# Moving the loads of B to SyncE's queue, a blocked layout of x, and more filler matmuls in the front of an FFT convolution with two dense layers

**Profile.** How to read it: one execution, slowest core, us unless ns; L and a number is a source line. 1 busy time by engine, 2 the same in 40 slices (tenths; PEclk the granted TensorE clock), 3 DMA queues, 4 the chain that set the end, 5 groups by cost and what they waited for, 6 DMA issues and landing times.

```text
span 2462.3 us, 31862 instructions
## 1 busy us (share of the span) xinstructions
PE 2425.8 (99%) x11494; PEld 2005.9 (81%) x11494; DVE 1385.9 (56%) x2385; ACT 1089.6 (44%) x2162; POOL 67.6 (3%) x134
## 2 busy tenths in 40 slices
PE   7799999999999999999999999999999999999999
PEld 4588888888888888888888888888888888888888
DVE  2467766677656765666554555455455545554554
ACT  4466656566556665555442333233333333333323
POOL 0200000000000000000000000000000000000000
PEclk9799999999999999999999999999999999999999
DMA  9552433233333332110100000000010001000000
GB/s 247 182 152 90 128 94 112 85 113 102 112 94 105 103 96 84 38 31 23 38 25 24 18 18 21 31 18 18 18 35 18 18 18 34 18 18 18 18 22 14
DMA packets 96461, 150.63 MB, mean 61 GB/s; under 512 B 9904, under 2 KB 59536, under 8 KB 96016
## 3 DMA queue, kind: packets, MB, share of 16 engines
q1 hardware_dynamic: 82672, 129.32, 16.9%
q0 software_dynamic: 13632, 19.27, 3.2%
HBM read 98.74 MB, written 49.81 MB: 60 GB/s over the span
## 4 chain that ended last, share of the span: by engine, by line
PE 96%; DMA 2%; ACT 1%; issue 1%; DVE 0%; POOL 0%; SPq 0%; ACTq 0%; POOLq 0%; DVEq 0%
PE psum L1169 26%; PE psum L1171 26%; PE psum L1170 26%; PE psum L1347 11%; PE psum L1349 5%; PE psum L1272 1%; DMA B_scratch<-b_out 1%; PE psum L1274 1%; PE psum L1181 1%; DMA filt0a<-filt 1%; DMA A_scratch<-a_out 0%; DMA b_in<-B_scratch 0%; PE psum L1224 0%; DMA w<-w_full 0%; POOL b_in L672 0%
## 5 line engine op out<-in xcount | busy, mean ns | idle before, releaser
L1064 DVE TENSOR_TENSOR act_out<-psum,act_out 128x512 f32<-128x512 f32 (+1 forms) x288 | 196.0, 681 | 564.9 <-ACT act_out L832 562.8
L832 ACT ACTIVATE act_out<-psum 128x512 f32<-128x512 f32 (+1 forms) x288 | 169.7, 589 | 773.9 <-PE psum L1171 773.9
L1041 DVE SCALAR_TENSOR_TENSOR prod<-psum,act_out 128x512 f32<-128x512 f32 (+1 forms) x384 | 260.9, 679 | 403.4 <-ACT act_out L804 402.9
L939 DVE TENSOR_TENSOR g_lo<-prod,g_hi 128x512 fp32r<-128x512 f32 (+1 forms) x672 | 450.5, 670 | 1.2 <-ACT g_hi L707 1.0
L1171 PE MATMUL psum<-z_hi,m_lo 128*128 128x512 f32 (+1 forms) x1152 | 448.3, 389 | 0.0
L1169 PE MATMUL psum<-z_hi,m_hi 128*128 128x512 f32 (+1 forms) x1152 | 447.5, 388 | 0.3 <-issue 0.3
L1170 PE MATMUL psum<-z_lo,m_hi 128*128 128x512 f32 (+1 forms) x1152 | 447.1, 388 | 0.0
L804 ACT ACTIVATE act_out<-psum 128x512 f32<-128x512 f32 (+1 forms) x384 | 226.1, 589 | 465.9 <-PE psum L1171 464.9
L707 ACT ACTIVATE g_hi<-prod 128x512 fp32r<-128x512 f32 (+1 forms) x672 | 413.1, 615 | 0.9 <-DVE prod L1075 0.9
L1347 PE MATMUL psum<-m_out,g_hi 128*128 128x512 f32 x1128 | 407.2, 394 | 1.0 <-DVE z_raw L1054 0.6
L1349 PE MATMUL psum<-m_out,g_lo 128*128 128x256 f32 x1128 | 315.9, 280 | 0.0
(11 more groups left out here) (86 smaller groups left out, 2533.8 us busy)
## 6 DMA issues: line engine op xcount, KB each, us to landing
filt_in<-filt SPq DMA_DIRECT2D x36, 512.0 KB, 4.0
out<-o_out SPq DMA_DIRECT2D x47, 256.0 KB, 2.4
z_scratch<-z_raw SPq DMA_DIRECT2D x23, 512.0 KB, 2.9
z_in<-z_scratch SPq DMA_DIRECT2D x23, 512.0 KB, 3.9
b_in<-B_scratch SPq DMA_DIRECT2D x122, 96.0 KB, 2.8
B_scratch<-b_out SPq DMA_DIRECT2D x38, 256.0 KB, 2.2
A_scratch<-a_out SPq DMA_DIRECT2D x50, 192.0 KB, 2.0
x_in<-x SPq DMA_DIRECT2D x48, 192.0 KB, 2.7
```

The source lines that it names most:

```text
L832: nc.scalar.activation(act_out[n % 2][:, 0:w], psum[:, 2 * (n % 2), 0:w], ACT.Sigmoid)\
L939: return nc.vector.tensor_tensor(dst, full, as_f32(hi), ALU.subtract)
L1041: nc.vector.scalar_tensor_tensor(out=prod[n % 2][:, 0:w], in0=psum[:, n % 3, 0:w], scalar=0.0, in1=act_out[n % 2][:, 0:w], op0=ALU.max, op ...
L1064: nc.vector.tensor_tensor(act_out[n % 2][:, 0:w], psum[:, 2 * (n % 2), 0:w], act_out[n % 2][:, 0:w], ALU.mult).then_inc(swish_done, 1)
```

**Timings so far.**

| what | value |
| --- | --- |
| measured, median of 3 | 2462.64 us (2460.39 to 2464.99) |
| the profiled execution | 2464.06 us |
| its span | 2462.3 us |
| TensorE busy | 2425.8 us (99%) |
| VectorE, ScalarE, GpSimd busy | 1385.9, 1089.6, 67.6 us |
| mean granted TensorE clock | 0.992 |
| data moved | 150.63 MB |
| chain that ended last | TensorE 96%, DMA 2%, ScalarE 1%, issue 1% |

**Computes.**

```python
def _attn_ref(x, filt_r, filt_i):            # x: 4 x 3008 x 256
    X = np.fft.rfft(x, axis=1)
    return np.fft.irfft(X * (filt_r + 1j * filt_i)[None], n=x.shape[1], axis=1)

def _moe_ref(x, w_in, w_out):                # 12032 tokens, 256 -> 2048 -> 256
    r = np.maximum(x @ w_in, 0.0)
    return (r * r) @ w_out

def _moe2_ref(x, w_gate, w_val, w_out):      # 256 -> 1536 (twice) -> 256
    g = x @ w_gate
    return (g / (1 + np.exp(-g)) * (x @ w_val)) @ w_out

# out = _moe2_ref(_moe_ref(_attn_ref(x)))
```

**Change tried.** The loads of B of the first batch are issued by SyncE and no longer by GpSimd, behind the first weight pieces; SyncE then waits until the last of them has landed before it issues the other weight pieces. x and the table of s1 are laid out on the host in blocks of two groups (for x 384 KB in one run). The first filter piece is loaded behind the A stores. The first call of `keep_busy` has 9 fillers instead of 4. The splits of the first layer's weights come one step later each, with the counts that wait for them. Nothing in s2_0 or s3_0 is changed.

```diff
-    w1_full = w1.transpose(2, 0, 1, 3)
+    w1_full = w1.reshape(PGS // 2, 2, PAIR, QP, ROWS).transpose(0, 3, 1, 2, 4)
...
-            return 1 if k == 0 else 3 * k + 2
+            return 1 if k == 0 else 3 * k + 1
...
-            return n + 2 + max(0, (n - 1) // 2)
+            return n + 2 + n // 2
...
-                lo, hi = PAIR * CUTS[k], PAIR * CUTS[k + 1]
-                sp.dma_start(x0[:, lo:hi, :], x_rows[0, :, lo:hi, :]).then_inc(x0_loaded[k], 16)
+                lo, hi = CUTS[k], CUTS[k + 1]
+                i = PAIR * (lo % 2)
+                sp.dma_start(x0[:, PAIR * lo:PAIR * hi, :], x[0, lo // 2, :, i:i + PAIR * (hi - lo), :])\
+                  .then_inc(x0_loaded[k], 16)
...
-                sp.dma_start(w1_0[:, lo:hi, :, :], w1_full[:, lo:hi, :, :]).then_inc(w1_0_loaded[k], 16)
+                i = lo % 2
+                sp.dma_start(w1_0[:, lo:hi, :, :], w1_full[lo // 2, :, i:i + hi - lo, :, :])\
+                  .then_inc(w1_0_loaded[k], 16)
...
+            def load_b0(n):
+                for u in (2 * n, 2 * n + 1):
+                    sp.wait_ge(b0_stored[u % 4], 16 * (u // 4 + 1))
+                for k in range(PAIR):
+                    sp.dma_start(b0_in[16 * n + k:16 * (n + 1):PAIR, :, :],
+                                 b_rows(0, k)[8 * n:8 * (n + 1), 0:PAIR * G0, :]).then_inc(b0_loaded, 16)
...
-                sp.dma_start(x_in[j % 4][:, :, :], x_rows[b + 1, :, PAIR * i:PAIR * (i + 1), :])\
+                sp.dma_start(x_in[j % 4][:, :, :], x[b + 1, i // 2, :, PAIR * (i % 2):PAIR * (i % 2 + 1), :])\
...
-            load_filter0(0)
             for n in range(len(A_CUTS) - 1):
                 store_a0(n)
+            load_filter0(0)
...
-            for u in (UPS - 2, UPS - 1):
-                store_last_b0(u)
+            for n in range(UPS // 2 - 2):
+                load_b0(n)
+            store_last_b0(UPS - 2)
+            load_b0(UPS // 2 - 2)
+            store_last_b0(UPS - 1)
             load_last_b0()
+            sp.wait_ge(b0_last_loaded, 16 * PAIR)
             for k in range(1, 4):
                 load_w_in(k)
                 load_w_out(k)
...
             for u in range(UPS - 2):
                 store_b0(u)
-                if u % 2 == 0 and u:
-                    load_b0(u // 2 - 1)
-            load_b0(UPS // 2 - 2)
             pool.dma_start(w23[:, :, :, :], w23_table).then_inc(consts_in, 16)
...
-                if n % 4 == 1 and n // 4 + 1 < W_IN // 2:
+                if n % 4 == 2 and n // 4 + 1 < W_IN // 2:
                     high_w_in(n // 4 + 1)
-                if n % 2 == 0 and n // 2 + 2 < M1_PIECES - W_IN:
-                    high_w_out(n // 2 + 2)
+                if n % 2 == 1 and 2 <= n // 2 + 1 < M1_PIECES - W_IN:
+                    high_w_out(n // 2 + 1)
...
-            keep_busy(4)
+            keep_busy(9)
...
+    x = np.pad(inputs["x"].reshape(b, Q, NP, d), ((0, 0), (0, QP - Q), (0, 0), (0, 0)))
+    x = x.reshape(b, QP, PGS // 2, 2 * PAIR, d).transpose(0, 2, 1, 3, 4)
```

More of the change, by code:

```diff
@@ L114, in build @@
           out):
-    B, S, D = x.shape[0], N1 * N2, x.shape[2]
+    B, S, D = x.shape[0], N1 * N2, x.shape[4]
     CH = D // P
@@ L126, in build @@
     STEPS2 = TILES * NF2
-    assert x.shape[1] == QP * NP and CH == 2 and PAIR * D == PIECE and M2_PIECES - M2_UP == NF2 // 2
+    assert x.shape[1:4] == (PGS // 2, QP, 2 * PAIR) and CH == 2 and PAIR * D == PIECE and M2_PIECES - M2_UP == NF2 // 2
     A_d = nc.dram_tensor("A_scratch", [B, K2, P, D], F32, kind="Internal").ap()
@@ L458, in _ @@
         def _(sp):
-            x_rows = x.rearrange("b (q p) d -> b q p d", p=NP)
             def load_x0(k):
-                lo, hi = PAIR * CUTS[k], PAIR * CUTS[k + 1]
-                sp.dma_start(x0[:, lo:hi, :], x_rows[0, :, lo:hi, :]).then_inc(x0_loaded[k], 16)
+                lo, hi = CUTS[k], CUTS[k + 1]
+                i = PAIR * (lo % 2)
+                sp.dma_start(x0[:, PAIR * lo:PAIR * hi, :], x[0, lo // 2, :, i:i + PAIR * (hi - lo), :])\
+                  .then_inc(x0_loaded[k], 16)
             def load_w1_0(k):
                 lo, hi = CUTS[k], CUTS[k + 1]
-                sp.dma_start(w1_0[:, lo:hi, :, :], w1_full[:, lo:hi, :, :]).then_inc(w1_0_loaded[k], 16)
+                i = lo % 2
+                sp.dma_start(w1_0[:, lo:hi, :, :], w1_full[lo // 2, :, i:i + hi - lo, :, :])\
+                  .then_inc(w1_0_loaded[k], 16)
             def store_a0(n):
@@ L666, in store_b0 @@
                 pool.dma_start(B_d[0, u], b0_out[u % 4][:, :, :]).then_inc(b0_stored[u % 4], 16)
[L668 to L673, removed]
             def load_w1(j):
@@ L1127, in _ @@
                     low_b(g)
-                if n % 4 == 1 and n // 4 + 1 < W_IN // 2:
+                if n % 4 == 2 and n // 4 + 1 < W_IN // 2:
                     low_w_in(n // 4 + 1)
-                if n % 2 == 0 and n // 2 + 2 < M1_PIECES - W_IN:
-                    low_w_out(n // 2 + 2)
+                if n % 2 == 1 and 2 <= n // 2 + 1 < M1_PIECES - W_IN:
+                    low_w_out(n // 2 + 1)
                 j = s1_at(n + 1)
@@ L1412 @@
     filt = np.concatenate([filt, filt], axis=1)
+    b, s, d = inputs["x"].shape
+    x = np.pad(inputs["x"].reshape(b, Q, NP, d), ((0, 0), (0, QP - Q), (0, 0), (0, 0)))
+    x = x.reshape(b, QP, PGS // 2, 2 * PAIR, d).transpose(0, 2, 1, 3, 4)
     w_in = pieces(inputs["moe_w_in"])
@@ L1416 @@
     arrays = {
-        "x": np.pad(inputs["x"], ((0, 0), (0, (QP - Q) * NP), (0, 0))),
+        "x": np.ascontiguousarray(x),
         "filt": np.ascontiguousarray(filt),
@@ L1425 @@
     args = [nc.dram_tensor(name, a.shape, F32, kind="ExternalInput").ap() for name, a in arrays.items()]
-    b, s, d = inputs["x"].shape
     out = nc.dram_tensor("out", [b * s, d], F32, kind="ExternalOutput").ap()
```

**Predicted.** The prediction took the time as the front's length plus an unchanged stretch of matmuls on a nearly always busy TensorE. It summed 9 + 2 + 2.5 - 1 = 12.5 us sooner, so 2450.1 us, between 2444 and 2457.

**After the run.** New time over old: 0.995, so faster.

The changed kernel takes 2450.76 us (median of 5 runs, 2448.91 to 2453.94) against 2463.64 us for the kernel before in the same five rounds: a ratio of 0.995, with a 95% interval of 0.9935 to 0.9965, or about 12.3 us less (8.6 to 16.0). One detail of the page before was misread above: not only the first of its 40 slices but each of the first two shows 0.7 for TensorE; after, both show 0.8.

What follows compares the result with a forecast made beforehand.

Steps and rivals of the forecast that it cites:

- Where the time is won: Behind the front TensorE is hardly ever idle, so what counts is when batch 1's inverse step starts, 86.72 us before.
- B's loads off GpSimd: First batch's front: stores follow their copies once the loads leave GpSimd's queue; last copy near 68 us, not 75.5; about 9 us.
- The layout and the filter's place: Start of the front: adjacent blocks and one filter piece out of the way end A stores 2 to 4 us sooner; 2 us left.
- B's last load: End of the front: the last B loads land about 3.5 us after issue, not 5.62, with weights held back; within the 9 us.
- The clock ahead of s4_0: Inverse step: a shorter TensorE gap before it spares 2 to 3 of its 5.42 us, counted as 2.5 us.
- One us taken off for the splits of ScalarE and VectorE: Behind the inverse step's start: six weight pieces, x and B start only then, while ScalarE and VectorE split; costs 1 us.
- The way to a slower time: Held-back weights and the B group behind them land too late, giving back 12 us and 6 more: 2469 us; slower 0.04.

Runs made afterwards that it cites:

- the three edits together: Changed kernel with B's last store before the fifth B load group, no weight hold-back, x and B before the last four weight pieces, 12 fillers before s4_0: ratio 0.9944.

**Why the forecast came out, and which of its terms did not.**

The forecast was 12.5 us less; measured were 12.3 us (a ratio of 0.995, interval 0.9935 to 0.9965). The main cause is that the last copy of the first batch's B ends 9.3 us sooner, at 66.8 us instead of 76.1. Two edits make most of that: B's loads no longer stand between the stores on GpSimd's queue, and the first filter piece is loaded behind the A stores. With the first taken back the changed kernel loses 7.9 us (0.9982 of the old time instead of 0.9950), with the second 6.4 us (0.9976). The first of these kernels also doesn't hold the weights back, which taken out by itself can't be told from the change (0.9958). That the sum came within 0.2 us is luck: its terms erred by up to 3.7 us and cancelled. The forecast had s4_0 11 us sooner, its own time 2.5 us shorter and 1 us lost behind; the traces have 9.8 us, nothing, and 2.7 us won.

**Where the time is won: right.** The forecast was that TensorE is hardly ever idle behind the front, so that an earlier first dense matmul shortens the kernel one to one. That matmul came 9.8 us sooner, and from 110 to 2440 us TensorE is busy for 2326.5 us in both traces.

**B's loads off GpSimd, put at 9 us: the mechanism was right, the attribution wrong.** The step said that without them the filters and A loads alone would set the pace and the last copy would fall to 68 us; it fell to 66.8 (from 76.1; the forecast's 75.5 is where that copy starts). The queue held the last copy through the buffers: ScalarE's copies of B waited 8.4 us for stores to land, and wait no more; with the loads back on GpSimd they wait 8.0 us again. But the forecast took the filter stream's present end for its own pace. With this edit alone in the kernel before, the fill of the last filter piece begins at 66.1 us instead of 62.6, the last copy fell to 73.0 us only, and the kernel took 0.9981 of its time, about 4.7 us less. With everything changed but these loads, the kernel took 0.9982, about 4.4 us less. The two paths run side by side, and the later one counts: with the loads on SyncE the last copy ends 6.9 us after that fill begins, in nine of eleven traces, and with them on GpSimd 13.1 to 13.6 us after, in all three. By one trace each, GpSimd's queue is worth 3.5 us in s4_0's start while the filter piece is early, and 7.4 us once it is late. By these traces the edits likely do more together than apart. The times don't show it: 4.7 and 4.4 us make 9.1, and the interval of the 12.3 us begins at 8.6.

**The layout and the filter's place, put at 2 us together: mis-sized.** The layout is worth nothing that could be seen: alone 0.9996 (0.9987 to 1.0005), and taken out of the changed kernel 0.9957 against 0.9950, with 247 GB/s in the first 20 us against 244. The inference from 216 GB/s in the front to a slow layout was wrong. The Trainium skill, in "DMA: Bandwidth & Descriptors", section "Latency and other measured facts", lists copies that slow down as their rows lie further apart in powers of two, from 207 GB/s at 512 KiB to 103 GB/s at 4 MiB. It says nothing of smaller distances: x's rows lay 32 KB apart here, and the run with the old layout shows them as fast as the blocked ones. The filter's place carries this term and much more. With the piece ahead of the A stores again, the changed kernel took 0.9976 instead of 0.9950 and its s4_0 began 6.0 us later. In that trace the DMA engines stand at a share of 0.59 in 30 to 35 us, while the first load of A waits for the last store to land; with the piece behind the stores they stand at 0.96. The forecast saw 512 KB less in front of the stores. It did not see that the piece falls into a hole that would be empty otherwise. In four traces with the piece ahead the A stores have landed by 30.5 to 32.2 us, in ten with the piece behind them by 27.2 to 29.1 us.

**B's last load, put at 3.5 us instead of 5.6: its length right, its worth not.** It took 3.3 us from issue to s4_0. The forecast laid that to the weights held back behind it; without the holding back it took 3.2 us. Before, the load that landed last was one of GpSimd's, issued at 80.3 us once its last store had landed, among the six weight pieces that SyncE issued from 80.4 us on. Now all loads of B stand ahead of the weights on SyncE, with or without the wait. With the loads back on GpSimd, among the weight pieces, the last one took 5.6 us again. So where they are issued is what counts; whether that is the order or the queue was not tried apart. And little of the 2 us arrived: from the last copy of B to s4_0 it took 10.6 us before and 10.1 after, since the last store is now issued 2.3 us behind its copy and takes 4.4 us to land. With that store issued ahead of the loads it stayed 10.3 us. GpSimd's table loads, issued from 81.4 us on before, now go out from 64.7 us on, ahead of that store; whether they slow it was not tried.

**The clock ahead of s4_0, put at 2.5 us: not there.** TensorE's gap ahead of s4_0 fell only from 7.5 to 6.2 us, the granted clock was 0.50 (1.2 GHz) as before, and s4_0 took 5.40 us in both kernels. With 15 filler matmuls there instead of 7 the gap was 1.5 us, the clock stayed at 1.00 (2.4 GHz) and s4_0 took 2.89 us. The term's size was right, and its condition was not met by the change.

**One us taken off for the splits of ScalarE and VectorE, behind the first dense matmul: wrong sign.** The change also moves the weight splits one step later, and the forecast gave that nothing. TensorE's wait ahead of the first s1 matmul of batch 1 fell from 3.0 to 2.0 us. With the splits where they were, it was 4.0 us, and the way there from the first dense matmul 1.2 us longer. The clock also stood higher behind it (0.66 instead of 0.50 in the next 5 us), so that 2.7 us more are won after the first dense matmul. That is 3.7 us better than forecast, and it makes up for the 2.5 us of the clock term and the 1.2 us by which s4_0 came less early than forecast.

**The way to a slower time** was weights and B landing after they are wanted. It was there, small: ScalarE waits 0.4 us for B. It is what stops the next step: with 15 fillers ahead of s4_0, TensorE waited 7.7 us behind it, and the kernel took 0.9971 instead of 0.9950, though 2.1 us of lateness in that run's front came on top.

What stays open: why the last filter piece, and with it the last copy, comes when it does (65.0 to 69.0 us in nine traces of alike fronts), and so whether any edit of 1 or 2 us gains. The lowest ratio, 0.9944, from the three edits together, can't be told from 0.9950.

**What to carry to other kernels.**

When two paths run side by side, taking one away is worth only the distance to the other, and the other may itself move. Here, with the first filter piece early, the last one was filled in at 61.7 and 62.6 us in two traces with B's loads on GpSimd, and at 65.7 and 66.1 us in two with them on SyncE. So price each path with the other one gone. Look in the table of stretches for the slice in which the DMA share falls because a load waits for a store to land, and put there a transfer that is wanted soon after. A faster step pays only if the data for the step behind it is already ordered: look at what lands next before filling a gap for the sake of the clock.

**What the runs showed of the hardware.**

- Rows of 4 KB that lie 32 KB apart in DRAM were read as fast as adjacent ones: 247 GB/s in the first 20 us, stores of A included, against 224 to 254 GB/s in nine traces with adjacent rows and otherwise alike fronts.
- The landing time of a store followed by a load of the same data leaves the DMA engines empty unless something else is queued: a share of 0.59 in 30 to 35 us, against 0.96 with one 512 KB load behind the stores.
- TensorE's clock is easily lost in a front: after 6.2 us idle and after 3.3 us idle s4_0 ran at 0.50 from start to end (5.40 us), after 1.5 us at 1.00 (2.89 us).
- Two traces of kernels with alike fronts can differ by 4 us in the same copy (65.0 and 69.0 us), more than most single edits here are worth; the last copy came 6.9 us behind the last filter piece in both.
